# Forming the second half of the first expert's low weights on VectorE instead of POOL

### Which function is being tuned?

```python
# attention: 2 x 8 heads, 768 positions, width 64; scores only inside a hash bucket
scores = np.where(q_bucket == k_bucket, scale * q @ k.T, -1e9)
x = softmax(scores) @ v                      # regrouped to 1536 tokens x 512
# experts: E = 8, F = 1024
expert_idx = np.argmax(x @ w_gate, axis=1)
for e in range(E):
    xe = x[expert_idx == e]
    out[expert_idx == e] = gate_w * (np.maximum(xe @ w1[e], 0.0) @ w2[e])
# feed-forward: width 1536
xn = out / rms(out) * rms_g
return (silu(xn @ w_gate2) * (xn @ w_val)) @ w_out
```

### Which lines change?

`split_half(0, 1)` is taken out of POOL's program. VectorE forms the same half with one operation, between the one-hot rows and the table of units, and signals it on a semaphore of its own; the counts that PE waits for on `w_split` go down by one.

```diff
+        second_half = sem("second_half")
...
                 if u == 0 and f == 0:
                     pe.wait_ge(first_parts, KD)
+                elif u == 0 and f == KF // 2:
+                    pe.wait_ge(second_half, 1)
                 elif f % (KF // 2) == 0:
-                    pe.wait_ge(w_split, 2 * k + f // (KF // 2))
+                    pe.wait_ge(w_split, 2 * k - 1 + f // (KF // 2))
...
                     if c % (KD // 2) == 0:
-                        pe.wait_ge(w_split, 2 * k + c // (KD // 2))
+                        pe.wait_ge(w_split, 2 * k - 1 + c // (KD // 2))
...
             for t in range(TT):
                 V.tensor_scalar(one_hot[:, t, :], columns[:, :], posf[:, t:t + 1], None, ALU.is_equal).then_inc(one_hot_ready, 1)
+            halves = [x.rearrange("p (j n) -> p j n", j=KD)[:, :, F // 2:F] for x in (low[0][:, :], ring[0][:, :], upper[0][:, :, 1])]
+            V.tensor_tensor(halves[0], halves[1], halves[2], ALU.subtract).then_inc(second_half, 1)
             own.link(V.memset(tabf[:, :], 0.0))
...
-            split_half(0, 1)
             for k in range(1, 2 * BLOCKS):
```

### Where does the old version spend its time?

How to read it: one execution, slowest core, us unless ns; L and a number is a source line. 1 busy time by engine, 2 the same in 40 slices (tenths; PEclk the granted TensorE clock), 3 DMA queues, 4 the chain that set the end, 5 groups by cost and what they waited for, 6 DMA issues and landing times.

```text
span 661.5 us, 14274 instructions
## 1 busy us (share of the span) xinstructions
PE 568.4 (86%) x5880; PEld 456.3 (69%) x5892; DVE 412.5 (62%) x693; ACT 337.3 (51%) x569; POOL 378.8 (57%) x239
## 2 busy tenths in 40 slices
PE   1789999999999766999999996498788799969995
PEld 0256667666667665999999995276666587758873
DVE  5778888888887584344444566655564555555552
ACT  1256556556556523755556775544544544444443
POOL 5187777787788759899998982021212421224224
PEclk9999999999999968999999999689999899999999
DMA  5975865866659527986777899200000100001001
GB/s 149 267 153 147 212 122 148 211 129 153 147 112 345 209 109 191 284 310 255 256 255 260 290 305 383 104 0 1 1 1 0 64 0 1 0 1 64 1 0 64
DMA packets 59872, 94.34 MB, mean 143 GB/s; under 512 B 30432, under 2 KB 35104, under 8 KB 58784
## 3 DMA queue, kind: packets, MB, share of 16 engines
q1 hardware_dynamic: 57888, 87.12, 45.1%
q0 software_dynamic: 1920, 6.31, 2.5%
HBM read 76.98 MB, written 6.30 MB: 126 GB/s over the span
## 4 chain that ended last, share of the span: by engine, by line
PE 50%; DVE 19%; issue 13%; ACT 7%; POOL 5%; DMA 3%; SPq 1%; DVEq 0%; POOLq 0%; ACTq 0%
PE psum L891 5%; PE psum L899 5%; PE psum L626 4%; PE psum L820 3%; PE psum L822 3%; PE psum L821 3%; PE psum L842 3%; PE psum L844 3%; PE psum L843 3%; ACT parts L1103 3%; DVE psum L1248 2%; PE psum L640 2%; PE psum L926 2%; PE psum L641 2%; PE psum L927 2%
## 5 line engine op out<-in xcount | busy, mean ns | idle before, releaser
L1673 POOL TENSOR_TENSOR s_rest<-gv,s_high 128x512 fp32r<-128x512 f32 x36 | 46.6, 1293 | 192.5 <-ACT s_high L1170 192.4
L1589 POOL TENSOR_TENSOR probs_lo<-probs 128x768 bf16<-128x768 f32 x80 | 119.3, 1499 | 56.6 <-ACT probs L1010 56.1
L1611 POOL TENSOR_TENSOR low<-ring 128x2048 bf16<-128x2048 f32 x39 | 139.1, 3601 | 8.8 <-DMA ring<-in_moe_w 8.8
L1010 ACT ACTIVATE probs<-psum 128x384 f32<-128x384 f32 x192 | 92.6, 489 | 73.8 <-PE psum L641 71.2
L1248 DVE TENSOR_REDUCE psum<-psum 128x1 f32<-128x768 f32 x96 | 88.6, 960 | 16.6 <-PE psum L626 15.9
L891 PE MATMUL psum<-cols_high,parts 128*128 128x512 f32 x288 | 79.9, 400 | 19.5 <-issue 17.1
L1479 DVE SCALAR_TENSOR_TENSOR parts<-parts,ring 128x1024 fp32r<-128x1024 f32 x36 | 53.9, 1496 | 54.4 <-ACT parts L1103 54.4
L891 PEld LDWEIGHTS psum<-cols_high,parts 128*128 128x128 f32 x288 | 53.1, 190 | 37.9 <-issue 27.5
L1038 ACT ACTIVATE hT<-psum 128x512 bf16<-128x512 f32 x80 | 47.4, 598 | 50.0 <-PE psum L822 50.0
L842 PE MATMUL psum<-hT,ring 128*128 128x0 bf16 x320 | 67.7, 236 | 5.4 <-issue 2.1
L1443 DVE SCALAR_TENSOR_TENSOR hT<-psum,hT 128x512 bf16<-128x512 f32 x80 | 53.7, 689 | 29.5 <-ACT hT L1038 28.5
(11 more groups left out here) (217 smaller groups left out, 1437.3 us busy)
## 6 DMA issues: line engine op xcount, KB each, us to landing
ring<-in_moe_w SPq DMA_DIRECT2D x20, 2048.0 KB, 8.6
pair_in<-in_qk SPq DMA_DIRECT2D x8, 1152.0 KB, 5.6
head<-in_qk SPq DMA_DIRECT2D x16, 384.0 KB
head<-in_qk SPq DMA_DIRECT2D x32, 192.0 KB, 6.1
head<-pair_in SPq DMA_DIRECT2D x32, 192.0 KB, 3.1
value<-in_v SPq DMA_DIRECT2D x16, 192.0 KB, 6.3
ring<-in_moe_w_gate SPq DMA_DIRECT2D x4, 768.0 KB, 10.5
ring<-in_moe_w_val SPq DMA_DIRECT2D x4, 768.0 KB, 11.2
```

The source lines that it names most:

```text
L1010: nc.scalar.activation(probs[h % 2][:, t, half * HALF:(half + 1) * HALF], bank(ST_BANK + n % 2)[:, 0:HALF], ACT.Exp, scale=SCALE).then_inc ...
L1589: G.tensor_tensor(probs_lo[par][:, t, :], probs[par][:, t, :], probs_up[par][:, t, :], ALU.subtract)\
L1611: G.tensor_tensor(half_of(lower, k, side), half_of(whole, k, side), half_of(high, k, side), ALU.subtract)\
```

### What were the times without the change?

| what | us |
|---|---|
| median of 3 timed runs (lowest, highest) | 664.11 (662.78, 667.16) |
| the profiled execution's own time | 663.4 |
| span of the profiled execution | 661.5 |
| PE busy in the span | 568.4 (86%) |
| POOL busy in the span | 378.8 (57%) |
| VectorE busy in the span | 412.5 (62%) |
| POOL L1611 (the half low parts), 39 of them, each | 3.60 |
| last one-hot row done on VectorE | 241.5 |
| table of units done on VectorE | 250.2 |
| last of the 12 scatters issued on POOL | 253.3 |

### What did the forecast say?

It took unit 1's start to be bound by its window, ready at 271.86 us whatever PE does. 0.2 won, 1.5 lost and a little for scatters, half believed, gave about plus 0.9 us: 665.0 us, range 662.0 to 667.3.

### Did it help?

New time over old: 1.0040, so close to no change.

The changed kernel takes 666.47 us (median of 20 runs) against 663.86 us for the kernel before (20 runs): 1.0040 times the time, with a 95% interval of 1.0027 to 1.0053. It is slower by 2.6 us, which is within 1%. One of the 20 runs, at 735.84 us, was disturbed and has no part in the ratio; without it the median is 666.22 us.

What follows compares the result with a forecast made beforehand.

Steps and rivals of the forecast that it cites:

- POOL holds PE for 3.94 us, and the change removes it: Second half of the first unit's hidden matmuls: PE waits 3.94 us for POOL's low part; the change removes this wait.
- VectorE needs about 2.3 us for the subtraction and passes this on to its table, so PE goes on 3.4 us sooner: VectorE's 128x2048 subtraction, about 2.3 us, delays its table and first hidden tile equally; PE resumes near 253.6, not 257.0.
- The early start does not reach the end, since the window is ready at 271.86 us whatever PE does: Before unit 1: first outputs start about 5 us earlier, but PE still needs ScalarE's window copy, ready at 271.86 us.
- 0.2 us is left to win: At unit 1's start: window ready at 271.86, PE began at 272.09 before the change, so only 0.2 us can be won.
- The clock falls behind the new wait and costs 1.5 us, of which the sum counted half: Before unit 1: a wait about 5 us long may drop PE's clock, losing about 1.5 us at a slow start; half believed.
- VectorE beside the scatters adds up to 0.5 us: At POOL's scatters: VectorE working beside them may add up to 0.5 us.

### Why was the prediction right in its course and too small in its size?

The cause of the slowdown is the fall of TensorE's clock behind a new wait of 5.6 us in front of unit 1. Sixty matmuls that nobody uses, run in that wait, took the changed kernel from 2.6 us above the kernel before to 0.3 us below it. A scatter of POOL that stands still beside VectorE's subtraction adds about 1 us, and the early start wins about 1.25 us. In what follows unit 1 is the second expert's block of tokens, its window is the copy of them that PE reads, the first and second outputs are the output matmuls of units 0 and 1, and a filled kernel is one with the sixty matmuls.

The forecast of 665.0 us lay 1.5 us under the 666.47 us measured, inside its range of 662.0 to 667.3. It owes part of that to luck: three terms of its sum were too small, and the win that was missed (about 1 us) made up for a part of the two losses.

- **POOL holds PE for 3.94 us, and the change removes it: right.** PE's wait fell to 1.68 us, the first outputs started 4.9 us sooner against the first scatter, and the granted clock of the stretch rose from 0.79 to 1.00.
- **VectorE needs about 2.3 us for the subtraction and passes this on to its table, so PE goes on 3.4 us sooner: right.** It took 2.27 us, and PE, then held by VectorE's first hidden tile, went on 15.89 us after the first scatter where it had been 19.32 us.
- **The early start does not reach the end, since the window is ready at 271.86 us whatever PE does: right in the main.** Unit 1 needs the window that ScalarE copies once the transposes are in, and in the changed kernel and in the one where nobody forms the half it began 0.1 us after that copy's end. The copy itself was not left where it was: in the changed kernel it began 0.85 us later against the first scatter. With the half left out entirely the kernel took 664.45 us beside 663.53 us before, where a start 5 us sooner would have given about 659.
- **0.2 us is left to win: too small.** With the half left out and the wait filled the kernel was 1.25 us faster than before (0.3 to 2.9 us by the interval). The 0.2 us was the slack of one trace, and by its first matmul of unit 1, at 271.96, it was 0.1 us. In that trace the window copy began 12.75 us after the first transpose was issued; in the five other traces it was 11.06 to 12.04 us. With transposes as quick as those, the old kernel's PE is later than its window and an earlier PE wins about a microsecond. That the kernel before has such executions was not seen in a trace of its own, so this reading is argued from the others.
- **The clock falls behind the new wait and costs 1.5 us, of which the sum counted half: the step that failed in size.** The price was taken from the old wait, 3.94 us long, behind which PE ran slowly for about 3.0 us. The new wait is 5.60 us long, and PE ran at half clock for 5.3 us behind it: 32 matmuls, where 62 took 5.2 us at full clock, so the 32 lost about 2.6 us, of which 2.3 us reach the second outputs by the traces. Filling it brought 2.9 us back in the changed kernel (2.6 us from the median of 666.22 us), and 2.2 us in the kernel without the half. The Trainium skill (TensorE: Matmul & The Clock Gate, section on HAM oscillation) describes this course, a burst that starts slowly after PE has waited for a DMA; the granted clock of 0.50 behind the transposes' wait agrees.
- **VectorE beside the scatters adds up to 0.5 us: too small.** The fourth scatter took 2.29 us in all three kernels with the subtraction and 0.96 us in all three without. The prediction gave no row for its 0.5 us. The scatters beside the one-hot rows took 1.22 us, but there a VectorE operation is over in 0.4 us. The scatter issued at 242.94 ended at 245.23, 0.84 us after the subtraction's end at 244.39, close to a whole 0.96 us: it seems to have stood still until VectorE was done. At the end this is worth about 1 us: between the two filled kernels, one with and one without the subtraction, the times differ by 0.97 us, which their spread does not set apart from zero, and the window copy began 1.11 us later. Where the subtraction was added alone, with POOL still forming the half, the kernel took 667.05 us, 3.5 us more than before: POOL's half came 1.34 us later, and behind the old wait, now 6.68 us long, PE ran slowly for 5.9 us in place of 3.0. In that kernel the window was not later, so the loss came by POOL's half and not by the window.

The sum of the measured terms, each a difference of medians: 1.25 won by the early start, 0.97 lost by the held scatter, 2.89 lost by the clock, together plus 2.6 us (2.64 and 2.4 us with the median of 666.22 us). They are steps from one kernel to the next and so add up by construction; what supports them is the traces, where the second outputs start 0.71 us sooner, then 0.72 us later, then 3.12 us later. The two steps under 1.3 us are near or below what two medians of a dozen runs can resolve; the clock's is clear of it.

### What carries over to other kernels?

A wait that is taken from an engine is worth no more than the slack of the next thing that engine needs; here that was a window fed by scatters and transposes, which the change itself made later. Where the engine is TensorE the wait that opens instead has a price of its own: read how the granted clock falls behind waits of that length before counting the move as neutral. Whether filling the old wait alone, with no work moved, would have made the kernel faster was not tried. One trace gives the slack of one execution only; where a DMA sets it, allow for about a microsecond either way (from the transposes' issue to the copy it was 11.06 to 12.75 us in six traces).

### What did the runs show of the hardware?

- An indirect DMA issued by POOL took 2.29 us beside a VectorE `tensor_tensor` of 128x2048 with both inputs in SBUF, and 0.96 us without it; this held in three traces each. The Trainium skill (SBUF — State Buffer, Who interferes with whom) states that a VectorE instruction with two SBUF inputs contends with a GpSimd instruction that reads SBUF, and these scatters read their offsets there: by that rule, the trace agrees. The same section tells of a probe in which `tensor_tensor` did not stall the DMA. The indirect form measured here was stalled, and the measurement decides. Which access of POOL's is held was not tried.
- The slow stretch behind a PE wait was not of one length. Counted by matmuls over 0.13 us apart, PE ran slowly for 3.0 us behind 3.94 us of waiting (19 matmuls), for 5.7 us behind 4.74 us (33), for 5.3 us behind 5.60 us (31) and for 5.9 us behind 6.68 us (36), in one trace each. Sixty matmuls without a use in such a wait kept the granted clock at 1.00 and made the kernel 2.2 to 2.9 us faster.
